# Attention with sink scores one tile ahead, k and q in thirds, row sums on TensorE and sink rows evacuated by ScalarE

## The diff under test

- k and q are loaded and split in thirds of 256 columns (`THIRDS`), each with a semaphore of its own. `high_k` of the later groups is on DVE and `high_q` on ACT, both in the steps of odd tiles; POOL makes 2 x 11 lows of a third each. Of group 0, ACT makes the highs of k and of two thirds of q, DVE the first third of q and its lows.
- A new `k_sink` holds the sink keys times the scale (`sink_keys`, on ACT). Sink scores are made for one tile in each step, for the tile of the next step (4 matmuls of 8 columns), into the tail of the bank of `out_ps`; they wait for `normed` of step j - 4 and `sinks_placed` of step j. DVE sums their two parts straight into `probs` (`place_sinks`). The scaling instruction (L384) goes.
- The row maximum is reduced with `negate=True`; the negation (L391) goes.
- v gets a column of ones per head (and one of zeros): `v_sb` is [P, 6, 4, 66], its loads are one DMA a head in rows of 256 B; the weighing matmuls have 66 columns, the sink one 264, and their 65th column of each head is the row sum. `exponentials` has no accumulator. `normalise` adds epsilon to the sums in PSUM, behind `summed`.
- Sink rows are evacuated by ACT within `evacuate`; the weighing waits for each half of the evacuations by itself.
- Fill matmuls (`FILL`) of 128 columns in PE's steps 2, 3, 25 and 26; the warm-up waits for `ident` alone; POOL's constants are in another order; the loops are unrolled, without branches.

The core of the diff:

```diff
-    LAG_T, LAG_O, LAG_N = 2, 3, 4
-    LAG_H = 3
-    HALVES = ((0, z.S // 2), (z.S // 2, z.S))
+    LAG_T, LAG_O = 2, 3
+    THIRDS = 3
+    FILL = {2: 8, 3: 4, STEPS + 1: 4, STEPS + 2: 8}
...
@@ sync @@
+            for n in range(GROUPS):
...
+                for p in range(THIRDS):
+                    count, c = n * THIRDS + p, third(p)
+                    if n > 0:
+                        sp.wait_ge(k_low_ready, count - THIRDS + 1)
+                    for part in (slice(0, z.DH), slice(z.DH, P)):
+                        sp.dma_start(raw[0][part, :, c], k[b, heads, :, c].rearrange("h d s -> d h s")).then_inc(k_loaded[p], 16)
...
+                if n >= 2:
+                    sp.wait_ge(normed, (n - 1) * z.QT)
+                for h in range(G):
+                    c = g * GC + h * z.DH
+                    sp.dma_start(v_sb[g][:, :, h, 0:z.DH], v[b, :, c:c + z.DH].rearrange("(i p) c -> p i c", p=P)).then_inc(v_loaded[g], 16)
...
@@ gpsimd @@
+            for count in range(1, GROUPS * THIRDS):
...
+                pool.wait_ge(k_high_ready, count + 1)
+                pool.tensor_tensor(k_split[g][:, 1, :, c], raw[0][:, :, c], k_split[g][:, 0, :, c].bitcast(F32), ALU.subtract).then_inc(k_low_ready, 1)
+                pool.wait_ge(q_high_ready, count + 1)
...
+                pool.tensor_tensor(q_hi, raw[1][z.DH:, :, c], q_hi.bitcast(F32), ALU.subtract).then_inc(q_low_ready, 1)
@@ tensor: score(j) @@
-                if i == 2:
-                    pe.wait_ge(sink_evac, (e + 1) * SINK_STEPS + g * SINK_STEPS // 2)
-                    for t in range(2, z.QT):
-                        for h in range(G):
-                            mm = pe.matmul(sink_scores_ps[:, t, h], q_of(g, h, t), k_split[g][:, :, h, 0:n_sink], start=True, stop=True)
+                if 1 <= i < z.QT - 1:
...
+                    if i % 2 == 1:
+                        pe.wait_ge(q_low_ready, n * THIRDS + (i + 1) // 2 + 1)
+                    if sink_step(j + 1) > 0:
+                        pe.wait_ge(sinks_placed, sink_step(j + 1))
+                    if j >= 4:
+                        pe.wait_ge(normed, j - 3)
+                    for h in range(G):
+                        mm = pe.matmul(sink_scores_ps[:, h], q_of(g, h, i + 1), k_sink[g][:, h], start=True, stop=True)
@@ tensor: weigh(j) @@
-                        mm = pe.matmul(out_ps[:, h, :], probsT[j % 2][:, h, side, :], v_sb[g][:, i - 1 + side, c],
+                        mm = pe.matmul(sums_ps[:, h, :], probsT[j % 2][:, h, side, :], v_sb[g][:, i - 1 + side, h, :],
...
+            for j in range(STEPS + LAG_O):
+                fill(j)
+                if 0 <= j - LAG_T < STEPS:
+                    transpose(j - LAG_T)
+                if j < STEPS:
+                    score(j)
+                if j >= LAG_O:
+                    weigh(j - LAG_O)
@@ scalar @@
+            for j in range(STEPS + LAG_T):
+                if 0 <= j - LAG_T < STEPS:
+                    evacuate(j - LAG_T)
+                if 0 <= j - 1 < STEPS:
+                    exponentials(j - 1)
...
+                        if i % 2 == 1:
+                            high_q((n + 1) * THIRDS + i // 2)
+                        if i == 4:
+                            sink_keys(n + 1)
@@ vector @@
-                    nc.vector.tensor_scalar(probs[j % 2][:, :, 2 * P:W], sink_scores[:, i], SCALE, None, ALU.mult).then_inc(sinks_placed, 1)
...
-                nc.vector.tensor_scalar(neg_max[j % 2][:], row_max[j % 2][:], -1.0, None, ALU.mult).then_inc(negated, 1)
+                nc.vector.tensor_reduce(neg_max[j % 2][:], probs[j % 2][:, :, lo:hi], AX_X, ALU.max, negate=True).then_inc(negated, 1)
...
+                nc.vector.tensor_reduce(probs[j % 2][:, :, 2 * P:W], sink_scores_ps.rearrange("p h w n -> p h n w"), AX_X, ALU.add).then_inc(sinks_placed, 1)
...
+                dve.wait_ge(summed, j + 1)
+                nc.vector.tensor_scalar(row_den[:], sums_ps[:, :, z.DH], SOFTMAX_EPS, None, ALU.add).then_inc(den_ready, 1)
...
+            for j in range(STEPS + 1 + LAG_O):
+                if 0 <= j - 1 < STEPS:
+                    softmax(j - 1)
+                if j < STEPS and place(j)[1] >= 2:
+                    place_sinks(j)
+                if 0 <= j - 1 - LAG_O < STEPS:
+                    normalise(j - 1 - LAG_O)
+                if 0 <= j - 1 < STEPS:
+                    n, i = place(j - 1)
+                    if i % 2 == 1 and n + 1 < GROUPS:
+                        high_k((n + 1) * THIRDS + i // 2)
```

More of the change, by code:

```diff
@@ L119, in attention, with place, third, sink_step @@
         normed = sem("normed")
+        def place(j):
+            return j // z.QT, j % z.QT
         def cols(i):
             return (P if i == 0 else 0), (2 * P if i < 2 else W)
[L125 to L146, removed]
+        def third(p):
+            return slice(p * THIRD, (p + 1) * THIRD)
+        def sink_step(j):
+            n, i = place(j)
+            return n * SINK_TILES + i - 2
         block = ctx.enter_context(nc.Block())
@@ L326, in evacuate, with high_k_act, high_q @@
-            def evacuate(b, j):
-                _, _, i = place(b, j)
+            def high_k_act(p):
+                act.wait_ge(k_loaded[p], 32)
+                act.activation(k_split[0][:, 0, :, third(p)], raw[0][:, :, third(p)], ACT.Copy).then_inc(k_high_ready, 1)
+            def high_q(count):
+                n, p = divmod(count, THIRDS)
+                act.wait_ge(q_loaded[p], (n + 1) * 32)
+                if count > 0:
+                    act.wait_ge(q_high_ready, count)
+                act.activation(q_split[n % 2][:, :, third(p)], raw[1][:, :, third(p)], ACT.Copy).then_inc(q_high_ready, 1)
@@ L328, in evacuate, with sink_keys @@
+            def sink_keys(n):
+                g = n % 2
+                act.wait_ge(k_low_ready, n * THIRDS + 1)
+                if n >= 2:
+                    act.wait_ge(sinks_scored, (n - 1) * SINK_TILES)
+                act.activation(k_sink[g][:], k_split[g][:, :, :, 0:n_sink].rearrange("p w h n -> p h w n").bitcast(F32),
+                               ACT.Copy, scale=SCALE).then_inc(k_sink_ready, 1)
+            def evacuate(j):
+                _, i = place(j)
                 side = 1 if i == 0 else 0
-                act.wait_ge(summed, done(b, j - 2))
+                if j >= 2:
+                    act.wait_ge(summed, j - 1)
@@ L401, in normalise @@
-            def normalise(b, j):
-                e, g, i = place(b, j)
-                dve.wait_ge(exped, G * done(b, j))
-                nc.vector.tensor_scalar(row_den[:], row_sum[j % LAG_N][:], SOFTMAX_EPS, None, ALU.add).then_inc(den_ready, 1)
-                dve.wait_ge(den_ready, done(b, j))
-                nc.vector.reciprocal(row_inv[:], row_den[:]).then_inc(inv_ready, 1)
-                dve.wait_ge(inv_ready, done(b, j))
-                dve.wait_ge(summed, done(b, j))
-                tile = nc.s_assert_within(e * z.QT + i, 0, z.TT - 1, skip_runtime_bounds_check_because="batch entry e is there: steps below 0 run from the second entry on")
-                x_part = keep.x_tok[:, bass.ds(tile, 1), g * GC:(g + 1) * GC].rearrange("p o (h d) -> p (o h) d", h=G)
-                nc.vector.tensor_tensor(x_part, out_ps[:, :, 0:z.DH],
-                                        row_inv[:].unsqueeze(2).to_broadcast([P, G, z.DH]), ALU.mult).then_inc(normed, 1)
-                if i == z.QT - 1:
-                    dve.sem_inc(v_used[g], 1)
```

327 lines of the change are left out of this document (161 added, 166 removed).

## What the kernel has to compute

```python
q, k, v: (2, 8, 768, 64) float32;  n_sink = 4, window = 128
scores = q @ k.T / sqrt(64)
keep = (key position < n_sink) | (0 <= query position - key position < window)
scores = where(keep, scores, -1e9);  scores -= max(scores, axis=-1)
a = exp(scores);  a /= sum(a, axis=-1) + 1e-9
attn_out = a @ v                    # -> x (1536, 512), then the experts
```

## Where the time went without the edit

| | |
|---|---|
| median of 3 runs | 630.32 us (629.43 to 630.80) |
| profiled execution | 631.54 us, of which 629.8 us are the span of the profile |
| PE | 562.7 us busy, 89% |
| DVE | 440.3 us busy, 70% |
| ACT | 306.8 us busy, 49% |
| POOL | 320.7 us busy, 51% |

### Its profile

How to read it: one execution, slowest core, us unless ns; L and a number is a source line. 1 busy time by engine, 2 the same in 40 slices (tenths; PEclk the granted TensorE clock), 3 DMA queues, 4 the chain that set the end, 5 groups by cost and what they waited for, 6 DMA issues and landing times. The chain is left out here.

```text
span 629.8 us, 9524 instructions
## 1 busy us (share of the span) xinstructions
PE 562.7 (89%) x3152; PEld 486.4 (77%) x3153; DVE 440.3 (70%) x471; ACT 306.8 (49%) x615; POOL 320.7 (51%) x245
## 2 busy tenths in 40 slices
PE   5669788799886999999978869999999999999996
PEld 5558777688786899999967648888888888888884
DVE  2699897987145142654442899999888888888883
ACT  2554545456350133443423646766656555765553
POOL 3444352420002265445502958779886667666673
PEclk9597978899998799999998979999999999999999
DMA  8781909930294385999903112110200000100001
GB/s 164 159 180 43 209 1 186 376 106 0 92 390 170 90 329 203 340 399 399 361 33 117 52 52 66 50 51 17 97 22 18 1 1 1 67 1 0 1 0 67
DMA packets 37780, 77.31 MB, mean 123 GB/s; under 512 B 3120, under 2 KB 14384, under 8 KB 37744
## 3 DMA queue, kind: packets, MB, share of 16 engines
q1 hardware_dynamic: 33616, 64.79, 33.3%
q0 software_dynamic: 2832, 9.70, 4.8%
q10 hardware_dynamic: 1296, 2.36, 1.0%
HBM read 63.21 MB, written 13.63 MB: 122 GB/s over the span
## 5 line engine op out<-in xcount | busy, mean ns | idle before, releaser
L1363 DVE RECIPROCAL den<-den 128x512 f32<-128x512 f32 x48 | 160.8, 3350 | 30.6 <-POOL den L1154 30.6
L1217 PE MATMUL moe_h_ps<-x_hi,work 128*128 128x512 f32 x384 | 99.2, 401 | 8.4 <-DVE g L1368 8.2
L1154 POOL TENSOR_TENSOR den<-den,side 128x512 f32<-128x512 f32 x48 | 62.2, 1297 | 65.8 <-ACT den L1290 65.7
L1217 PEld LDWEIGHTS moe_h_ps<-x_hi,work 128*128 128x128 f32 x384 | 72.9, 191 | 26.7 <-DVE g L1368 9.0
L1236 PE MATMUL o_ps<-w_out_hi,g_hi 128*128 128x512 f32 x192 | 76.5, 399 | 0.4 <-ACT g_hi L1312 0.4
L1237 PE MATMUL o_ps<-w_out_lo,g_hi 128*128 128x512 f32 x192 | 75.8, 395 | 0.0
L863 PEld LDWEIGHTS h_ps<-xT,w_sb 128*128 128x128 f32 x576 | 68.4, 199 | 2.3 <-issue 1.7
L863 PE MATMUL h_ps<-xT,w_sb 128*128 128x128 f32 x576 | 68.7, 282 | 1.4 <-ACT xT L890 1.4
L1147 POOL TENSOR_TENSOR g_lo<-g,g_hi 128x512 fp32r<-128x512 f32 x48 | 63.1, 1315 | 11.0 <-ACT g_hi L1312 11.0
L1156 POOL TENSOR_TENSOR g<-g,square 128x512 f32<-128x512 f32 x48 | 63.5, 1324 | 1.7 <-ACT g L1295 1.7
L311 PE MATMUL out_ps<-v_sb,probsT 128*128 128x128 f32 x352 | 53.7, 314 | 6.0 <-DVE x_tok L411 6.0
(11 more groups left out here) (168 smaller groups left out, 1063.9 us busy)
## 6 DMA issues: line engine op xcount, KB each, us to landing
w_raw<-in_w SPq DMA_DIRECT2D x32, 512.0 KB, 6.4
w_sb<-in_w SPq DMA_DIRECT2D x8, 2048.0 KB, 11.2
k_raw<-in_k SPq DMA_DIRECT2D x16, 384.0 KB, 7.2
q_raw<-in_q SPq DMA_DIRECT2D x16, 384.0 KB, 9.6
rows_dram<-zero_rows SPq DMA_DIRECT2D x1, 4864.0 KB, 18.2
w_in_raw<-in_w_in POOLq DMA_DIRECT2D x8, 512.0 KB, 5.6
w_out_raw<-in_w_out SPq DMA_DIRECT2D x16, 256.0 KB, 2.6
v_sb<-in_v SPq DMA_DIRECT2D x4, 768.0 KB
```

What stands on the lines that cost most here:

```text
L1154: pool.tensor_tensor(den[d][:], den[d][:], side[c % 2][:], ALU.add).then_inc(den_ready, 1)
L1217: mm = pe.matmul(h_ps[bank % HB][:], w[:, k, f], x[:, k, :], start=n == 0 and k == 0, stop=n == len(parts) - 1 and k == z.KD - 1)
L1363: nc.vector.reciprocal(den[d][:], den[d][:]).then_inc(inv_ready, 1)
```

## Measured

The kernel now needs 4.6% less time.

The changed kernel takes 601.22 us (median of 4 runs, 598.18 to 606.52) against 630.56 us of the kernel before on the same chip: ratio 0.9535, 95% interval 0.948 to 0.959. A second set gave 600.3 us (597.99 to 604.79, 6 runs), ratio 0.9526 [0.949, 0.9562]. The profiled execution took 603.59 us. A ratio leaves out executions that are more than 1.5% above the fastest of the same kernel, and a median takes in all. In the table, all rows but the first and the last are times from the start of the span, in us.

The account below looks back on a forecast made before the run. Bound: DVE, stalled by POOL, in 14 of 24 attention steps, PE in the rest. Attention ends at 37.5 + 84.5 + 15.5 = 137.5, 30.0 us earlier; profiled 601.5, less 1.2 for the median: 600.3 us, range 591 to 615.

Parts of the forecast that it names:

- The mechanism: Attention, DVE: L384 and L391 wait 29.2 us for POOL; 14 of 24 steps last 7.11 us instead of 4.16.
- rival B: Attention, DVE: row_den, though reading PSUM, queues behind POOL's q piece; 12 us over 11 pieces, 612 us; chance 0.06.
- Start: Attention up to the fifth softmax, at 40.41 us before: predicted at 37.5 us, between 34.5 and 41.
- Middle: Attention from the fifth to the last softmax: 19 steps of 4.45 us, 84.5 us instead of 112.9.
- mixed clock: Attention's start: fifth scores reckoned to end at 37 us with PE's clock mixed.
- Weighing: PE's matmuls of probsT with v: bound by weights, 16 records of 66 columns take 1.78 to 1.89 us.
- D: PE's weighing: narrow matmuls cost by their columns, 0.97 us, a full PE step 4.0; 590 us; chance 0.07.
- End: From the last softmax to attention's end: 15.5 us, between 15 and 17, against 14.2 before.
- Behind attention: Stages after attention: untouched, starting relative to its end, so their time does not change.
- C: Attention: PE held at 1.2 GHz for most of the stage, a full step 8.7 us; 662 us; chance 0.03.
- A: Attention: narrower weighing lowers the granted clock, mean staying at 0.86, middle 98 us; 614 us; chance 0.17.
- E: Attention, DVE: thirds give POOL 22 pieces that high_k meets, 11 stalls up to 2.3 us; 615 us; chance 0.05.

Follow-up runs that it names:

- series of three kernels: The kernel before with DVE's small TENSOR_SCALARs taken out one after the other (L391, then L384, then row_den): 628.52, 616.34 and 603.13 us.
- the third kernel: The kernel before without L391, without L384 (scaling once a group) and without row_den, epsilon left out of the denominator: 603.13 us, ratio 0.958.
- the second kernel: The kernel before with the negation folded into the maximum and L384 made a TENSOR_REDUCE, scaling once a group: 616.34 us, ratio 0.9791.

## Afterwards

### Why the prediction was right, and where it was right by luck

The forecast, 600.3 us, is 0.9 below the median, and the profiled execution took 603.6 instead of 601.5. By its steps:

*The mechanism.* L384 and L391 waited for POOL; without them the steps with POOL fell from 7.11 to 4.4 to 4.6. Held, and shown by the series of three kernels: attention ends at 138.43 in the third, 29.1 of the 30.0 us of the whole change. What I had not seen is how far it reaches: I counted 29.2 us in two groups and took `row_den`, at 3.9 us in all, as harmless. It was only never the first to meet POOL; with the others gone it waits 17.3 us. That the changed kernel reads it from PSUM is thus a part of the gain; my sum had it at nothing, and only rival B gave it a price, for the case that PSUM did not help. What it would cost there with its source in SBUF was not tried; in the kernel before it was 13.2 us.

*Start: 37.5 predicted, 35.38 measured.* k landed at 25.1 and q at 27.5 (26 and 28.5), the third softmax came at 25.72 (27), ACT was free at 29.45 (29.5). Each came about 1 us early, so the 4 us for v in rows of 256 B were too much by as much, if k and q flowed as assumed. One check of mine failed: I named waits of 5 us or more for both casts, and ACT's was 3.31.

*Middle: 84.5 predicted, 86.3 measured.* The steady step is a little better than the 4.45 I took: 18 steps from 43.17 to 121.72, 4.36 each. One step in front of them, 35.38 to 43.17, took 7.79 us at half clock. The "mixed clock" of my sum covered the start up to 37 us; behind it I had no step at half clock. A few steps took 4.0, below the 4.2 I had named as the least.

```profile
35.38 1.23 DVE L433 SCALAR_TENSOR_TENSOR probs<-scores_ps,mask 128x1024 f32<-128x1024 f32 x1 [2.30 <-PE scores_ps L271]
...
43.17 1.23 DVE L433 SCALAR_TENSOR_TENSOR probs<-scores_ps,mask 128x1024 f32<-128x1024 f32 x1 [2.63 <-PE scores_ps L271]
```

*Weighing: 1.78 to 1.89 predicted, 1.83 measured* (1.84 for the one at 122.25). The weights bound it, D fell; the Trainium skill's time by the weights' columns (TensorE: Matmul & The Clock Gate, "LDWEIGHTS") is the side that the rows support, not the formula by the moving columns that "Back-to-back issue gap" gives for an isolated matmul.

*End: 15.5 predicted, 15.86 measured.* The terms as I listed them do not add up to 15.5: 14.2 + 1.5 + 0.9 - 0.7 = 15.9, and with it the forecast would have been 600.7. Of these terms only the fills were tried alone: without them the end took 14.64 us where the clock held almost to its end, 1.2 less and not 0.9, and 16.46 where it fell before. The last fills, sink matmuls and weighing on PE:

```profile
132.15 2.00 PE L497 MATMUL scores_ps<-ident 128*128 128x128 f32 x16
134.08 0.71 PE L321 MATMUL out_ps<-v_sink,sink_probsT 16*128 16x264 f32 x2
134.72 2.00 PE L326 MATMUL out_ps<-v_sb,probsT 128*128 128x66 f32 x16
```

*Behind attention: unchanged predicted, 1.9 us longer measured.* This is the step that failed. The instructions are the same, but the clock they meet is not: behind its attention the changed kernel has 3.4 us at half clock before routing gets going and 16.9 us in three stretches of routing, together 20.3; the kernel before had 13.7 in three stretches. The first of them, in the kernel after and in the one before:

```profile
138.60:142.00 3.40, 3.40 (x17) 3.10 (x17) 0.00 (x0) 1.20 (x2) 0.55 (x6) 0.52 1.05 369
```

```profile
167.50:188.10 20.60, 16.47 (x145) 16.09 (x145) 7.18 (x16) 10.68 (x17) 0.73 (x7) 1.00 0.96 351
```

The clock goes with the scatter of the runs too: of the first four, the two with a mean clock of 0.963 took 598.2 and 598.8 us, the two with 0.948 and 0.949 took 606.5 and 603.6; in which stage they differ can't be told from the one that was profiled. "Any later stage longer than before" was one of my signs of being wrong, and it came. The forecast was right for the mechanism and the size of its gain; that the attention's end came out to 0.1 us is luck: -2.1 in front, +1.8 in the middle, +0.4 at the end.

*Sums that decided nothing.* ACT's busy time a group was given as about 21 us. Its terms give 17.8: 17.9 + 3.0 + 1.5, less 4.6 for the accumulator reads (18.3 us in all four groups). Measured were 19.5 us in the 26.2 from 56.70 to 82.87. C's prices add up to 9.0 for a full step, not 8.7.

*The rivals.* A (the clock falls, 614) did not happen in the steady part, but it is real: narrow weighing cost 5 to 9 us in the kernel before and 3 to 5 in the third kernel. B (`row_den` behind POOL, 612) fell: 24 times 0.152 to 0.164 us, though only 2 of the 24 started inside a subtraction of POOL. The rule of the Trainium skill (VectorE: DVE Perf Modes, "Mode 2×_2P": sources in SBUF alone) that speaks against B agrees with the pair L445 and L466 above (three waits from SBUF, none from PSUM in five). C (slower, 662) was far off: no step of the steady part was at half clock. E (thirds meet `high_k`, 615) fell: L475 took at most 0.694 us.

### What to carry to other kernels

When a small instruction of one engine is seen to wait for another engine, look for all instructions of its form on the path, also those that take their normal time: the wait goes to the first that meets the other engine, and here three small ones had to go for the gain of the rebuilt stage. A wait of DVE or ACT for a transfer that nobody needs yet holds up all that is queued behind it: moved behind the work it blocked, it was worth 6 us here. Most of that came, by an estimate from the rows above, through TensorE's clock: 12.6 us of busy PE at half clock would be about 6.3 at full, of the 8.3 us by which attention ended earlier. And a gain on one stage is not safe until the granted clock of the next has been read.

### What was not expected of the hardware

- A `TENSOR_SCALAR` of 4 elements a partition waits for POOL's subtraction when its source is in SBUF (up to 2.29 us, mean 0.72, in the second kernel) and does not when it is in PSUM (0.15 to 0.16 us, 7 times inside a subtraction in two kernels). A `TENSOR_REDUCE` over an axis of one, SBUF to SBUF, does a copy's work in 0.158 us without waiting.
- The granted clock fell from 1.00 to 0.57 at 59.5 us with PE busy for all of the 16.5 us before, behind 16 records of 8 columns followed by 16 of 66. It fell at two of three such places; followed by 16 of 128, in the kernel without the waits, at none of three.
- 66 columns instead of 128 in a matmul with new weights each time save 0.05 us in 16 records (1.84 instead of 1.89).
- POOL took 2.37 us for a subtraction of 128x1024 and as long for one of 64x1024, so that half of the partitions saved nothing here.
